# One copy of the second head's output bank, and GpSimd sums head by head

**Profile.** One profiled execution on the slowest core, in us unless ns is written; L12 is line 12 of the kernel. 1 busy time (PEld: TensorE's weight loads), 2 busy tenths in 40 slices (PEclk: granted clock), 3 DMA queues, 4 the chain that ended last, 5 costly groups with the idle time before them and its releaser, 6 DMA issues.

```text
span 718.6 us, 12443 instructions
## 1 busy us (share of the span) xinstructions
PE 705.7 (98%) x3908; PEld 632.5 (88%) x3908; DVE 386.6 (54%) x692; ACT 336.5 (47%) x737; POOL 203.0 (28%) x252
## 2 busy tenths in 40 slices
PE   8999999999999999999999999999999999999998
PEld 7889999899998889888888889888999998989887
DVE  5999898998989875564636555132311131122112
ACT  4898888989888953343324454231111111111110
POOL 2536574655747872000000374061000000000000
PEclk9999999999999999999999999999999999999999
DMA  8676867668666001000020132131200020001001
GB/s 178 156 166 153 203 132 182 157 142 198 134 157 148 13 1 33 1 7 0 0 64 1 55 128 89 30 117 45 88 1 0 1 88 0 0 0 45 1 0 46
DMA packets 59521, 53.10 MB, mean 74 GB/s; under 512 B 33888, under 2 KB 48736, under 8 KB 58528
## 3 DMA queue, kind: packets, MB, share of 16 engines
q1 hardware_dynamic: 57920, 52.29, 28.9%
q10 hardware_dynamic: 1568, 0.39, 0.3%
HBM read 23.57 MB, written 3.15 MB: 37 GB/s over the span
## 4 chain that ended last, share of the span: by engine, by line
PE 87%; DVE 4%; DMA 3%; ACT 2%; issue 2%; POOL 1%; SPq 0%; ACTq 0%; POOLq 0%; DVEq 0%
PE psum L713 78%; PE psum L729 7%; DMA chunks<-chunks 3%; DVE chunks L1285 1%; DVE row_min L1329 1%; PE psum L944 1%; PE psum L805 1%; ACT chunks L1085 1%; DVE chunks L1293 1%; ACT o_main L1072 1%; PE psum L837 1%; ACT x L1119 0%; SPq L368 0%; ACT chunks L1072 0%; DVE res L1556 0%
## 5 line engine op out<-in xcount | busy, mean ns | idle before, releaser
L713 PE MATMUL psum<-chunks 128*128 128x512 f32 (+2 forms) x1200 | 254.7, 359 | 1.6 <-ACT x L1119 1.5
L713 PEld LDWEIGHTS psum<-chunks 128*128 128x128 f32 x1200 | 210.1, 188 | 26.0 <-ACT x L1119 2.5
L1538 DVE SCALAR_TENSOR_TENSOR al<-psum,ah 128x384 fp32r<-128x384 f32 x64 | 35.7, 558 | 201.2 <-ACT ah L1263 201.2
L713 PE MATMUL psum<-uTh,chunks 128*128 128x384 f32 x512 | 141.6, 339 | 0.0
L1263 ACT ACTIVATE ah<-psum 128x384 fp32r<-128x384 f32 x64 | 31.5, 493 | 221.3 <-PE psum L713 221.3
L1285 DVE TENSOR_TENSOR chunks<-psum,chunks 128x384 fp32r<-128x384 f32 x242 | 128.3, 550 | 12.6 <-ACT chunks L1072 10.4
L713 PE MATMUL psum<-chunks,ah 128*128 128x512 f32 x384 | 121.9, 399 | 0.0
L522 POOL TENSOR_TENSOR chunks<-raw,chunks 128x512 f32 (+4 forms) x48 | 68.1, 1444 | 169.7 <-ACT chunks L1072 168.4
L713 PE MATMUL psum<-chunks,v_split 128*128 128x384 f32 x384 | 112.0, 373 | 1.6 <-ACT o_main L1072 0.9
L729 PE MATMUL psum<-ident,x 128*128 128x128 f32 x660 | 107.0, 276 | 3.6 <-DVE chunks L1285 2.8
L729 PEld LDWEIGHTS psum<-ident,x 128*128 128x128 f32 x660 | 81.3, 141 | 18.6 <-DVE chunks L1285 6.8
(11 more groups left out here) (89 smaller groups left out, 589.1 us busy)
## 6 DMA issues: line engine op xcount, KB each, us to landing
chunks<-chunks SPq DMA_DIRECT2D x15, 576.0 KB, 4.7
raw<-in_moe_w_ch_dram SPq DMA_DIRECT2D x32, 256.0 KB, 2.8
chunks<-chunks SPq DMA_DIRECT2D x15, 384.0 KB, 6.3
vn<-in_v_dram SPq DMA_DIRECT2D x16, 192.0 KB, 3.7
out_dram<-res SPq DMA_DIRECT2D x12, 256.0 KB, 2.1
chunks<-chunks SPq DMA_DIRECT2D x15, 192.0 KB, 6.4
x<-in_q_dram SPq DMA_DIRECT2D x14, 192.0 KB, 2.9
chunks<-in_bucket SPq DMA_DIRECT2D x14, 192.0 KB, 3.8
```

The source lines that it names most:

```text
L713: return nc.tensor.matmul(dst, a, b, start=start, stop=stop)
L1538: nc.vector.scalar_tensor_tensor(out=al[:, f % 2, :], in0=bank(f % 2, HALF), scalar=0.0, in1=ah[:, f % 2, :].bitcast(F32), op0=ALU.max, op ...
```

**Timings so far.**

| | us |
|---|---|
| median of 3 executions | 720.23 (720.1 to 720.41) |
| the profiled execution | 720.46 |
| its span | 718.6 |
| TensorE busy | 705.7 (98%) |
| VectorE busy | 386.6 (54%) |
| ScalarE busy | 336.5 (47%) |
| GpSimd busy | 203.0 (28%) |
| one ScalarE copy of half a bank, 64x384, to `o_cross` | 0.47 |
| one GpSimd shift, 64x384 | 0.83 |
| one GpSimd addition, 128x384 | 1.02 |

**Reference program.**

```python
def reference(**kwargs):
    attn_out = _attn_ref(**attn_kwargs)          # 2 x 8 heads, 768 x 64, float32
    x = attn_out.transpose(0, 2, 1, 3).reshape(B, S, H * D)
    x = _moe_ref(x=x, **moe_kwargs)              # shift-mix, relu squared, sigmoid gate
    return _moe2_ref(x=x, **moe2_kwargs)         # low-rank mix, relu MLP, residual

def _attn_ref(q, k, v, proj):
    q_bucket, k_bucket = ...                     # 6 sign bits of q @ proj, k @ proj
    scores = scale * np.matmul(q, k.transpose(0, 1, 3, 2))
    scores = np.where(q_bucket[..., None] == k_bucket[..., None, :], scores, -1e9)
    attn = np.exp(scores - scores.max(-1, keepdims=True))
    attn = attn / (attn.sum(-1, keepdims=True) + 1e-09)
    return np.matmul(attn, v)
```

**Modification.** For the first seven pairs ScalarE copies head 1's bank as one block of 128 rows into `o_cross`. GpSimd adds head 0's parts early (`add_low`), and once head 1's bank is copied it shifts head 1's high rows to rows 64 to 127 of `o_main` and adds head 1's low rows there. The last pair keeps the old way. One wait for `mixed` is added in the last pair's step.

```diff
+            def add_low(p, c):
+
+                nc.gpsimd.tensor_tensor(o_main[0:64, c], o_main[0:64, c], o_cross[0:64, c],
+                                        ALU.add).then_inc(low_summed, 1)
+                pool.wait_ge(low_summed, 2 * p + c + 1)
+
-            def add_parts(p, c):
+            def add_parts(p, c, last=False):
 
                 pool.wait_ge(ot_copied, 4 * p + 3 + c)
-                nc.gpsimd.tensor_tensor(o_main[:, c], o_main[:, c], o_cross[:, c], ALU.add).then_inc(x_summed, 1)
+                if last:
+                    nc.gpsimd.tensor_tensor(o_main[:, c], o_main[:, c], o_cross[:, c], ALU.add).then_inc(x_summed, 1)
+                    return
+                pool.wait_ge(widened, 4 * p + 3 + c)
+                nc.gpsimd.tensor_tensor(o_main[64:128, c], o_cross[0:64, c], ones[0:64, :].to_broadcast([64, HALF]),
+                                        ALU.mult).then_inc(high_shifted, 1)
+                pool.wait_ge(high_shifted, 2 * p + c + 1)
+                nc.gpsimd.tensor_tensor(o_main[64:128, c], o_main[64:128, c], o_cross[64:128, c],
+                                        ALU.add).then_inc(x_summed, 1)
+                pool.wait_ge(x_summed, 2 * p + c + 1)
...
                     mix_block_0(0)
                     mix_block_0(1)
+                    pool.wait_ge(mixed, 2)
                 if not first:
                     add_parts(p - 1, 1)
...
                 if not last:
                     shift_low(p, 0)
+                    add_low(p, 0)
                 widen(p, 1)
...
                 shift_low(p, 1)
+                if not last:
+                    add_low(p, 1)
                 widen(p, 2)
-                add_parts(p, 0)
+                add_parts(p, 0, last)
...
-            add_parts(PAIRS - 1, 1)
+            add_parts(PAIRS - 1, 1, True)
...
-            def copy_parts(g, p, h, c):
+            def copy_parts(g, p, h, c, last=False):
 
                 act.wait_ge(av_done, 6 * (g + 1))
                 if h == 0:
                     wait(act, x_parts, parts_of_x(p - 1, c, 2))
                     to(o_main[:, c], bank(OTB, HALF)).then_inc(ot_copied, 1)
+                elif not last:
+                    act.wait_ge(low_summed, 2 * p + c + 1)
+                    to(o_cross[:, c], bank(OTB, HALF)).then_inc(ot_copied, 1)
                 else:
                     act.wait_ge(shifted, 2 * p + c + 1)
                     to(o_cross[64:128, c], bank(OTB, HALF)[0:64])
```

More of the change, by code:

```diff
@@ L227, in attention_mlp_kernel @@
         shifted = sem("shifted")
+        low_summed = sem("low_summed")
+        high_shifted = sem("high_shifted")
         x_summed = sem("x_summed")
@@ L1162, in round_ @@
                     if kt == LAG - 1 and not (first and u == 0):
-                        copy_parts(4 * p + u - 1, p + (u - 1) // 4, (u - 1) // 2 % 2, (u - 1) % 2)
+                        copy_parts(4 * p + u - 1, p + (u - 1) // 4, (u - 1) // 2 % 2, (u - 1) % 2, end)
                     use = EXTRA.get(m)
@@ L1179, in _ @@
             round_(PAIRS, last=True, end=True)
-            copy_parts(4 * PAIRS - 1, PAIRS - 1, 1, 1)
+            copy_parts(4 * PAIRS - 1, PAIRS - 1, 1, 1, True)
             def copy_g(j):
```

**Predicted.** The prediction took TensorE to bound the attention part and summed 720.2 us, minus 1 for shorter ScalarE copies, plus 1.3 for GpSimd's late scaling in the last pair, to about 720.6 us, range 719.4 to 721.8.

**Effect.** The kernel needs nearly the same time, 0.19% more.

Over 19 executions of each, the change takes 721.89 us (median) where the kernel before takes 720.41 us. The ratio is 1.0019 (95% interval 1.0013 to 1.0026), about 1.4 us slower. The prediction gave 720.6 us with a range up to 721.8, and the median lies 0.1 us above that. Its sum started from the 720.2 us of the first three executions of the kernel before; 1.0019 times that is 721.6 us, near the upper end of the range.

A forecast was written before the change was run, and what follows sets the result against it.

The forecast's parts named there:

- the saved ScalarE time lies almost wholly off the path: Attention part: of 6.6 us ScalarE copying removed, TensorE gains only 0.1 to 0.2 us per pair, about 1 us together.
- In the steady pairs GpSimd has room: Steady pairs: GpSimd can take the added work, since ScalarE's inverse-row copies wait for TensorE 12 times, for GpSimd once.
- The cost comes where ScalarE's copy of the inverse rows waits for GpSimd in the last pair: Last pair's start: GpSimd's scaling of x comes 1.0 to 1.4 us later; TensorE loses 1.2 to 1.4 us, not won back.
- Gain and cost together, -1 and +1.3: Whole kernel: shorter copies give 1 us, the last pair's late scaling costs 1.3 us; 720.2 becomes about 720.6 us.
- The strongest way to end slower: Last pair's whole delay reaches TensorE and meets another, steady pairs give nothing: 722.0 us; slower by over 0.2% given 0.15.

**Why the prediction was right in its place and wrong in its sizes.**

The main cause: in the last pair GpSimd, loaded with the shift and the additions of the pair before and then with the mixing tiles, finishes scaling x so late that ScalarE waits 2.7 us for it and TensorE 3.2 us. The wait eats all that TensorE had gained up to there, and behind it TensorE runs at half its clock for some 3 us, which costs 1.1 us more. With the change left out of the seventh pair, the one ahead of the last, the kernel took 719.0 us, against 720.7 us before; with the change in that pair alone, 722.9 us; with the whole change and TensorE kept busy ahead of the wait by matmuls whose output nothing reads, so that in seven of ten executions the clock didn't fall, 720.7 us.

Point by point:

- *TensorE bounds the attention part, and the saved ScalarE time lies almost wholly off the path, about 1 us together.* The direction was right, the size too small. The change in the first six pairs alone gave 1.6 us on the whole kernel. It doesn't come from the waits that the trace names, since the one of 0.26 us in each steady pair is still there. In each pair TensorE starts one group of transposes 0.2 us sooner, at a place where the trace of before shows no wait: there these transposes start 1.66 us behind the group ahead of them, after the change 1.44 us. With ScalarE's two half copies put back, the gap was 1.66 us and the pair 30.5 us again. The two groups, before and after:

```profile
168.99 0.55 PE L729 MATMUL psum<-ident,x 128*128 128x128 f32 x3 [0.26 <-DVE chunks L1285]
...
170.65 0.55 PE L729 MATMUL psum<-ident,x 128*128 128x128 f32 x3
```

```profile
167.99 0.55 PE L750 MATMUL psum<-ident,x 128*128 128x128 f32 x3 [0.26 <-DVE chunks L1309]
...
169.43 0.49 PE L750 MATMUL psum<-ident,x 128*128 128x128 f32 x3
```

- *In the steady pairs GpSimd has room.* Right: they became shorter, 30.2 us against 30.5, with 25 us more work on GpSimd in all.
- *The cost comes where ScalarE's copy of the inverse rows waits for GpSimd in the last pair, and puts TensorE back by 1.2 to 1.4 us, not won back.* The place was right. The size held for the step that the prediction looked at: from the start of the mixing tiles to the end of the scaling GpSimd needs 8.68 us (232.65 to 241.33) where it needed 7.57 (233.32 to 240.89). But the seventh pair's early additions and its other shift stand ahead of the mixing tiles, and these start 1.0 us later than in the kernel with the change left out of that pair (232.65 against 231.63). Together the scaling ends 2.0 us later than there (241.33 against 239.30), and so does TensorE's wait (242.72 against 240.68).
- *Gain and cost together, -1 and +1.3, leave 0.3 us.* (From 720.2 that gives 720.5, where the prediction says about 720.6.) At the end of the wait the traces show 0.45 us (242.72 against 242.27). That is luck: the gain was 1.6 and the cost 2.0, and the two errors nearly cancel. The step that failed is that the sum ended there. It let TensorE's loss be the lateness of GpSimd's result, and didn't ask how long TensorE would stand idle. TensorE came to this place 2.6 us earlier than before (the matmuls ahead of the wait end at 238.90 + 0.60 = 239.50 us, before the change at 241.52 + 0.60 = 242.12) and so waited 3.2 us, and the idle time itself had a price. From the end of the wait to the last output block the change takes 16.27 us where the kernel before takes 15.20. That 1.07 us is most of the 1.4 us by which the change is slower. The start of the mixing tiles and the matmuls ahead of this place before the change:

```profile
233.32 0.83 POOL L623 TENSOR_TENSOR xf<-xT,one_minus_mu 128x384 f32<-128x384 f32 x1
...
241.52 0.60 PE L713 MATMUL psum<-chunks,v_split 128*128 128x384 f32 x2
```

- *The strongest way to end slower: the delay meets another in the next mixing tiles and the steady pairs give nothing back, 722.0 us.* The time came near to this, but not by this way: the steady pairs did give back, and ScalarE waits for the scaling only that once.

The executions of the change show the same without any edit. The two of the nineteen whose mean granted clock stayed at 1.000 took 720.52 and 720.70 us; in the other seventeen it was 0.995 to 0.998, and they took 721.5 to 723.2 us.

The Trainium skill (TensorE: Matmul & The Clock Gate, section "Part 1: The HAM clock gate") says that the clock has two states, 1.2 and 2.4 GHz, and that idleness brings the lower one. The trace agrees: behind the wait the granted clock is 0.50 from 243 to 246 us, and back at 1.00 from 247 us on.

**What to carry to other kernels.**

When work moves from a busy engine to one with room, look for the stretch where the second engine has no room, and add up there, not over the span: GpSimd was 32% busy on average, and one place in the last of eight pairs decided the time. Count there all the work that the change puts ahead of the place, not only the last step before it. Engines that get faster ahead of such a place arrive earlier and wait longer; where the one that waits is TensorE, price the idle time by the clock behind it as well as by the lateness of what it waits for. A change that gains in a loop and loses in its last pass can be kept for the loop alone.

**What the runs showed of the hardware.**

- In the profiled executions, waits of 3.21 us (twice) and 2.45 us in a dense stretch were followed by half the clock; a wait of 1.61 us with small matmuls ahead of it was not. The half clock cost 1.0 to 1.1 us each time: from the end of the wait to the last output block 16.27, 16.28 and 16.22 us, for work that takes 15.20 us before the change and 15.19 with the small matmuls. (With the change left out of the seventh pair it took 15.51 us at the full clock, so some 0.3 us can have other causes.) The drop doesn't come in every execution: the mean clock was 1.000 in 2 of 19 with the change, in 4 of 10 with the change in the seventh pair alone and in 2 of 8 with two half copies. Where the border lies, the runs don't show.
- Half the rows cost almost as much as all. GpSimd's addition takes 1.01 us on 64 partitions by 384 elements (mean of 14) and 1.02 us on 128; ScalarE's copy of a bank takes 0.47 us for 64 rows and 0.49 us for 128. So one copy of all rows saves ScalarE a whole copy, and an addition split by rows costs GpSimd twice. The Trainium skill (GPSIMD Engine Reference, section "2. Architecture") says that each of its 8 cores works on its own 16 partitions, which fits.
